# Linear attention in fp32: both small products on 64-column and 64x64 tiles of TensorE

**Trace summary.** One profiled execution on the slowest core, in us unless ns is written; L12 is line 12 of the kernel. 1 busy time (PEld: TensorE's weight loads), 2 busy tenths in 40 slices (PEclk: granted clock), 3 DMA queues, 4 the chain that ended last, 5 costly groups with the idle time before them and its releaser, 6 DMA issues.

```text
span 1193.6 us, 17265 instructions
## 1 busy us (share of the span) xinstructions
PE 1174.0 (98%) x6617; PEld 983.1 (82%) x6617; DVE 516.9 (43%) x1044; ACT 338.1 (28%) x734; POOL 11.2 (1%) x25
## 2 busy tenths in 40 slices
PE   6999999999899999999999999999999999999998
PEld 6999999945666788888888888888888888888887
DVE  6666677341555443433443343334334333433332
ACT  4444454311411223332222222122222222221110
POOL 2000000000100000000000000000000000000000
PEclk9999999999999999999999999999999999999999
DMA  6222235899667310100110010001001100100111
GB/s 124 61 60 59 62 77 179 320 349 389 232 212 229 80 44 18 45 9 1 36 36 1 10 44 18 2 27 44 1 1 44 28 1 18 36 1 18 44 44 53
DMA packets 76324, 91.29 MB, mean 76 GB/s; under 512 B 42464, under 2 KB 42592, under 8 KB 76256
## 3 DMA queue, kind: packets, MB, share of 16 engines
q1 hardware_dynamic: 76256, 90.34, 24.3%
HBM read 81.41 MB, written 4.72 MB: 72 GB/s over the span
## 4 chain that ended last, share of the span: by engine, by line
PE 95%; DMA 2%; DVE 2%; SPq 0%; ACT 0%; issue 0%; ACTq 0%
PE ps L1147 22%; PE ps L1146 22%; PE ps L1145 22%; PE ps L910 6%; PE ps L1131 6%; PE ps L881 5%; PE ps L892 1%; PE ps L868 1%; PE ps L869 1%; PE ps L870 1%; PE ps L1027 1%; PE ps L844 1%; PE ps L1093 1%; DMA wslot<-in_moe_w_dram 1%; PE ps L1049 1%; PE ps L965 1%
## 5 line engine op out<-in xcount | busy, mean ns | idle before, releaser
L1147 PE MATMUL ps<-w2hl,hsp 128*128 128x512 f32 x1152 | 452.8, 393 | 0.0
L1146 PE MATMUL ps<-w2hl,hsp 128*128 128x512 f32 x1152 | 451.2, 392 | 0.0
L1145 PE MATMUL ps<-w2hl,hsp 128*128 128x512 f32 x1152 | 449.4, 390 | 0.0
L765 DVE SCALAR_TENSOR_TENSOR hsp<-ps,hsp 128x384 fp32r<-128x384 f32 x384 | 192.0, 551 | 525.3 <-ACT hsp L529 525.3
L529 ACT ACTIVATE hsp<-ps 128x384 fp32r<-128x384 f32 x384 | 163.1, 491 | 651.6 <-PE ps L1131 651.6
L1147 PEld LDWEIGHTS ps<-w2hl,hsp 128*128 128x128 f32 x1152 | 216.4, 188 | 46.0
L1146 PEld LDWEIGHTS ps<-w2hl,hsp 128*128 128x128 f32 x1152 | 216.5, 188 | 42.5
L1145 PEld LDWEIGHTS ps<-w2hl,hsp 128*128 128x128 f32 x1152 | 216.8, 188 | 42.2 <-issue 0.3
L773 DVE SCALAR_TENSOR_TENSOR acc<-ps,p_cur,acc 128x512 f32<-128x512 f32 x126 | 93.5, 742 | 12.8 <-PE ps L1147 12.8
L910 PE MATMUL ps<-kv_sb,qp 128*128 128x96 f32 (+1 forms) x640 | 73.3, 268 | 0.5 <-ACT kv_sb L425 0.5
L881 PE MATMUL ps<-vbd,kp 128*128 128x130 f32 x576 | 71.0, 275 | 0.9 <-ACT kp L438 0.9
(11 more groups left out here) (165 smaller groups left out, 732.3 us busy)
## 6 DMA issues: line engine op xcount, KB each, us to landing
wslot<-in_moe_w_dram SPq DMA_DIRECT2D x68, 512.0 KB, 11.0
w1late<-in_moe_w_dram SPq DMA_DIRECT2D x56, 256.0 KB, 5.6
w2raw<-in_moe_w_dram SPq DMA_DIRECT2D x56, 256.0 KB, 2.7
qst<-in_q_dram SPq DMA_DIRECT2D x8, 576.0 KB, 4.6
kst<-in_k_dram SPq DMA_DIRECT2D x8, 576.0 KB, 4.7
vbd<-in_v_dram SPq DMA_DIRECT2D x32, 144.0 KB, 3.5
out_dram<-acc SPq DMA_DIRECT2D x16, 256.0 KB, 2.0
a_all<-ast SPq DMA_DIRECT2D x28, 128.0 KB, 2.4
```

The source lines that it names most:

```text
L765: V.scalar_tensor_tensor(out=hsp[par][:, 1, ft, :], in0=hidden_bank(n, ft)[:, :CH], scalar=0.0, in1=hsp[par][:, 0, ft, :].bitcast(FP32), o ...
L1145: M(ps[4 + tt][:, :], hi, w[:, 0, ft, :], start=(ft == 0), stop=False)
L1146: M(ps[4 + tt][:, :], hi, w[:, 1, ft, :], start=False, stop=False)
L1147: ins = M(ps[4 + tt][:, :], lo, w[:, 0, ft, :], start=False, stop=(ft == FT - 1))
```

**Old kernel.**

| what | value |
|---|---|
| time, median of 3 runs | 1196.35 us (1196.18 to 1196.94) |
| span of the profiled execution | 1193.6 us |
| TensorE busy | 1174.0 us, 98% |
| VectorE busy | 516.9 us, 43% |
| ScalarE busy | 338.1 us, 28% |
| features times values (L881), records | 576 |
| numerator (L910), records | 640 |
| granted TensorE clock, all 40 slices | 9 (tenths, 9 is 90% or more) |

**Task.**

```python
def phi(x):
    proj = np.einsum('bhsd,df->bhsf', x, w_phi)
    proj = proj - np.max(np.abs(proj), axis=-1, keepdims=True)
    return np.concatenate([np.exp(proj), np.exp(-proj)], axis=-1)
q_p, k_p = (phi(q), phi(k))
kv = np.einsum('bhsf,bhsd->bhfd', k_p, v)
z = np.sum(k_p, axis=2)
num = np.einsum('bhsf,bhfd->bhsd', q_p, kv)
den = np.einsum('bhsf,bhf->bhs', q_p, z)[..., None] + 1e-06
return (num / den).astype(np.float32)
```

**Patch.** Features times values is cut into 64x64 tiles: head r on rows 64r to 64r + 63, and each half w of the 128 features on columns of its own, by that head's 65 columns alone. Head r now gathers in bank 4 + r, both pairs and both feature halves side by side, so both banks are complete only with the last product, and the copies to `kv_sb` both wait for it. The first product of a unit keeps 128 columns. The numerator is cut into tiles of 64 weight columns, by 66 columns instead of 96.

```diff
@@ -28,7 +28,8 @@
 OPENING_BANKS = [0, 6, 7, 1, 4, 5, 0, 6, 7]
 VW = DH + 1
 KVW = 2 * VW
-NW = 96
+NW = 66
+QW = 64
 CH = 384
 NC = N // CH
 TPC = CH // P
@@ -421,7 +422,7 @@
                 A((qT_hi, kT_hi)[which][:, t0:t0 + n, :], tin_bank(which, u, g)[:, :P * n], ACT.Copy).then_inc(tin_hi, 1)
 
             def kv_out(u, a):
-                act.wait_ge(kv_ready, 2 * u + a + 1)
+                act.wait_ge(kv_ready, 2 * u + 2)
                 A(kv_sb[:, 2 * KVW * a:2 * KVW * (a + 1)], ps[4 + a][:, :2 * KVW], ACT.Copy).then_inc(kv_stored, 1)
 
             def q_features(u, g):
@@ -443,9 +444,8 @@
                         q_features(u - 1, g)
                     if own and prev and g < NTG:
                         t_hi(1, u, g)
-                    if prev and g == 3:
-                        kv_out(u - 1, 0)
                 if prev:
+                    kv_out(u - 1, 0)
                     kv_out(u - 1, 1)
                 else:
                     for g in range(NTG):
@@ -878,9 +878,14 @@
                 total = 4 * UP
                 for i in range(total * g // NG, total * (g + 1) // NG):
                     a, c, j = i // (2 * UP), i // UP % 2, i % UP
-                    ins = M(ps[4 + a][:, KVW * c:KVW * (c + 1)], kp[:, UP * a + j, c, :], vbd[:, UP * a + j, :], start=(j == 0), stop=(j == UP - 1))
-                    if i % (2 * UP) == 2 * UP - 1:
-                        ins.then_inc(kv_ready, 1)
+                    width = NF if i == 0 else QW
+                    for w in range(0, NF, width):
+                        for r in range(2):
+                            rows = slice(64 * r, 64 * r + 64)
+                            ins = M(ps[4 + r][w:w + width, VW * (2 * a + c):VW * (2 * a + c + 1)], kp[rows, UP * a + j, c, w:w + width],
+                                    vbd[rows, UP * a + j, VW * r:VW * (r + 1)], start=(j == 0), stop=(j == UP - 1))
+                    if i == total - 1:
+                        ins.then_inc(kv_ready, 2)
 
             def t_shifted(u, g):
 
@@ -906,8 +911,9 @@
                     a, r = h // 2, h % 2
                     for c in range(2):
                         col = UP * P * a + S * r + P * i
-                        o = (2 * a + c) * KVW + VW * r
-                        ins = M(ps[6 + i % 2][0:m, NW * h:NW * h + NW], qp[:, c, col:col + m], kv_sb[:, o:o + NW], start=(c == 0), stop=(c == 1))
+                        o = 2 * KVW * r + VW * (2 * a + c)
+                        for w in range(0, m, QW):
+                            ins = M(ps[6 + i % 2][w:w + QW, NW * h:NW * h + NW], qp[:, c, col + w:col + w + QW], kv_sb[:, o:o + NW], start=(c == 0), stop=(c == 1))
                 ins.then_inc(num_ready, 1)
 
             def step(u, own=True, prev=True, nxt=True):
```

**Effect.** Change in run time: -0.52%.

The changed kernel took 1190.68 us (median, 1188.2 to 1191.75) against 1196.64 us for the kernel before: a ratio of 0.9948, 95% interval 0.9935 to 0.996. It is faster by 6.0 us; the forecast was 1159 us, faster by 37, and the time lies outside its range. The profiled executions are single ones; those of the changed kernel and of its variants took 0.2 to 5.4 us longer than the medians given here.

What follows compares the result with a forecast made beforehand. The prediction took attention to be bound by TensorE, busy all 168.00 us; 7 units saving 5 us each and about 6 in the last make 41 us, less 4 for weight loads: 37 us, so 1159 us, 80% range 1147 to 1176.

Steps and rivals of the forecast that it cites:

- a term that it put at nothing: TensorE's attention passes: the forecast priced time per pass and included no time for bringing the added instructions to the engine.
- The last step: Last attention unit, which has no projections: forecast to save about 6 us, beside 5 us for each of 7 other units.
- the second failed step: TensorE pass prices: features times values 4.6 us at 16 ns, numerator 4.5 us at some 30 ns; 7.5 us less per unit.
- the heart of the forecast: TensorE's small tiles in attention: they overlap, as elsewhere in the kernel, at 16 ns per features times values pass.
- gave back 2.5 us a unit: VectorE in attention, at 19.1 us a unit plus waits of its chain, becomes the limit; 2.5 us of each saving lost.
- The 4 us priced for late weights of the next stage: After attention: weight loads of the next stage catch up in part, taking 4 us off the 41 us saved.
- tiles that don't overlap: Features times values: 64x64 passes take some 55 ns each, 62 us more against 20 us saved, about 1238 us; slower: 0.07.

**Why the gain was 6 us and not 37.**

**The main cause: instructions that came late, above all since TensorE's loop body grew too large to be branched back to for free.** The change makes the passes of a loop turn 1,036 instead of 484, about 2,130 instructions instead of 1,030. At each of the two backward branches TensorE then stood still for 4.65 and 4.71 us, and its granted clock fell from 1.00 to 0.50 (2.4 to 1.2 GHz) and stayed there for about 4 us after the work had resumed. That cost 11.4 us. With the same passes in the same order, but the loop turned over one step of the attention pipeline instead of two (the half body), the kernel took 1179.3 us instead of 1190.7: both stops are gone. With the steps written out and no branch at all it took 1179.4 us. The queue that brings instructions moved 19 packets in the last two turns of the changed loop, and none in five turns of the half body. The step of the prediction that failed here is a term that it put at nothing: it counted what a pass costs and had no term for bringing 2,208 more passes to the engine. The Trainium skill ("Runtime: NRT & Kernel Launch", "Instruction fetch mechanics") says that a taken branch to a target outside what is held forces a fetch before work goes on; the trace agrees, at 4.7 us a time. The same section of the Trainium skill gives TensorE room for 2,048 instructions. Here a body of about 1,870 (features times values tiled alone) stopped too, for 2.8 us, and one of about 1,280 (the numerator alone) didn't, so the measurement decides and the room to plan with is less.

**The last step was forecast to save 6 us and lost 2.0.** It has no projections, runs through its instructions fastest, and runs them while 512 KB weight loads keep the DMA engines busy at about 410 GB/s. TensorE stopped there for 1.97 us and again for 0.74 us, with the clock at 0.50 for most of the time from 216 to 227 us, and the step went from 19.5 to 21.5 us. With the half body and those loads held back until the first half of the step was done, the DMA engines moved 3 GB/s, the stop vanished, and the step took 15.2 us; with the half body alone it took 20.6. So the step's own work did shrink, by 4.3 us against the kernel before; late instructions, with the slow clock behind them, took some 6.3 us, if the rest of the step is alike in both. With the branches that is 17.7 of the 32.6 us by which the forecast missed in the profiled executions.

**The passes were priced right in kind but too low, the second failed step.** That the tiles overlap was the heart of the forecast, and they do: 17.5 ns per 64x64 pass (forecast 16) and 34 ns per column-tile pass (forecast 30). The first group with its 128-column product goes at 25 ns (1.30 us for 52), and the numerator of 64 rows, which has only one tile, at 72 ns (1.15 us for 16); the forecast priced these like the rest. Per unit of four heads (there are 8), features times values fell from 8.1 to 5.33 us (1.30 + 3 x 0.98 + 1.09; forecast 4.6), and the numerator from 8.5 to 5.5 us (4 x 1.09 + 1.15; forecast 4.5). TensorE gave up 5.7 us a unit where 7.5 were forecast, 12.6 us over seven units.

**The forecast gave back 2.5 us a unit because VectorE would become the limit. The size was about right (2.9 us on average, 3.2 in an undisturbed looped step), which is partly luck, as the reason was only part of the story.** With the division cut from three operations to one on the half body (epsilon and reciprocal left out), only 3.4 us were saved in all, as the wait for the division (1.12 us a step) was replaced by a longer wait for the low parts of the next queries (0.47 to 1.00 us). What holds the second half of a step, where the numerator stands beside the key projections, is, as far as the trace shows, a chain through ScalarE's exponentials and copy and VectorE's subtraction, about 1.5 us a step. A further 0.7 us in each half is in no wait that the profile shows. It comes in where passes of one tile shape follow those of another: a 64x64 group starts 0.20 us after the last projection pass (61.55 to 61.75 us), where a whole-array pass follows after 0.12; five such entries make 0.4 of the 0.7 us. That is read, not isolated by a run. The Trainium skill ("TensorEngine Tiling (Array Packing)", "Key Properties") says that changing the tiling mode drains the engine; the 0.20 us beside 0.12 fits that.

**The numerator's tiling was worth almost nothing where it stands.** With it alone the kernel took 1194.3 us, against 1196.6 before. It took 3.0 us of passes from each second half, which became 0.8 us shorter, and the half behind it grew by 0.4 us or, at a lower clock, by 1.6. With features times values tiled alone each undisturbed first half fell by 2.05 us, but the kernel took 1196.7 us: two stops at the branches with the slow clock behind them took back 9.9 us, and the last step grew by 4.9.

**The 4 us priced for late weights of the next stage didn't come.** Attention ended 4.4 us earlier and the span is 4.3 us shorter. With the half body, where attention ended 16.0 us earlier, the span was 13.8 us shorter, so an earlier end can lose some 2 us behind it.

The sum of the misses in the profiled executions, against the 37 us that were forecast: 11.4 (branches) + 12.6 (passes of seven units) + 2.8 (give-back) + 8.0 (last step) + 1.8 (opening) - 4 (weights) = 32.6, which leaves the 4.4 us seen. The later opening (first transposes of unit 0 at 24.75 us instead of 22.98) isn't explained; the half body, whose opening is the same code, had it at 22.92, and the others of these kernels anywhere from 22.7 to 24.4 us, so it may be scatter.

The forecast named one way to a slower kernel, tiles that don't overlap, at 55 ns a pass. It is ruled out by the 17.5 ns.

**What to carry to other kernels.**

Cutting a product into small tiles multiplies instructions, so count those of the loop body as well as the passes, and turn the loop over the smallest unit that the buffers allow: here that alone was worth 11.4 us (1190.7 to 1179.3), nearly twice the change itself. A queue of instruction packets that stays busy inside a loop says that the body is fetched again each turn. Where TensorE's stream gets dense, look at what else the DMA engines carry at that moment: the stop of 3.3 us in the last step was gone when the weight loads were held back. And before speeding up a half of a pipeline, look for the wait that comes next: 3.0 us fewer passes gave 0.8 us.

**What the runs showed of the hardware beyond that.**

- Size alone doesn't tell whether a loop stops. The expert loop of this kernel has, counted the same way, about 2,090 instructions in its body and shows no stop at its one backward branch, at some 224 ns a pass; instructions were fetched all through it (34 packets behind 330 us). A body of about 1,870 with passes of 17.5 ns among them stopped for 2.8 us. Where the limit lies, and how it hangs on pace, stays open.
- A short wait can cost more than itself. In the kernel with the half body, waits of 1.1 us and 0.47 us at the end of a step left TensorE's clock at 1.00 in most steps, but in two of six looped steps it went to 0.50, and the first half behind took 13.62 instead of 12.39 us. With the division shortened, where one wait of 1.00 us stood in place of the two, it stayed at 1.00 from 48 to 168 us. The half body's clock from 73 to 77 us (same columns as the stretches above, length first; the clock is the third figure from the end):

```profile
73.00:74.00 1.00, 0.79 (x5) 0.80 (x6) 0.93 (x5) 0.12 (x1) 0.00 (x0) 0.72 1.20 272
74.00:75.00 1.00, 1.00 (x6) 1.00 (x6) 0.75 (x3) 1.00 (x4) 0.00 (x0) 0.50 0.40 73
...
76.00:77.00 1.00, 1.00 (x43) 1.00 (x45) 0.89 (x2) 0.00 (x0) 0.00 (x0) 0.58 0.00 0
```

- In the kernel before TensorE never waited in the looped steps and kept the clock at 1.00 throughout; of the kernels with waits, the half body's time spread over 6.0 us in four executions (1175.56 to 1181.6), against 3.8 us in 19 executions of the kernel before (1195.16 to 1198.93).
